# Batch 0's query and key rows in pieces of 768 bytes, turned head by head as products with the identity

### Which function is being tuned?

```python
def reference(q, k, v, mu_k, mu_r, w_k, w_v, w_r, w_in, conv_w, w_out):
    # q, k, v: (4, 8, 576, 64) f32; heads 0..3 local (0 <= i-j < 32), heads 4..7 strided (i >= j, i%32 == j%32)
    scores = np.where(masks, q @ k.transpose(0, 1, 3, 2) / 8, -1e9)
    x = (softmax(scores) @ v).transpose(0, 2, 1, 3).reshape(4, 576, 512)
    x_prev = shift_by_one_token(x)
    xk = mu_k * x + (1 - mu_k) * x_prev
    xr = mu_r * x + (1 - mu_r) * x_prev
    y = sigmoid(xr @ w_r) * (np.maximum(xk @ w_k, 0) ** 2 @ w_v)      # 512 -> 1024 -> 512
    h = np.maximum(y @ w_in, 0)                                       # 512 -> 1024
    c = conv3_over_tokens(h, conv_w)
    return (h * sigmoid(c)) @ w_out                                   # (4, 576, 512)
```

### What does the change do?

Three tokens of one head that follow one another in memory now go to one partition as a single piece of 768 bytes, where each token of each head was a piece of 256 bytes. A transfer covers two heads and all 288 tokens of the half, where it covered four heads and 96 tokens: two transfers for each of query and key, and each kind of head and half, where there were three. On TensorE a product takes one head (64 columns of weights) and every third token, and writes it with a stride of three into its half of the partitions; before, a transpose took two heads together and wrote 96 tokens side by side. The first half's turning waits for a pair's transfer, in the order queries, then keys, where it waited for a run of 96 tokens.

```diff
-            rows = sb("rows", [ROWS, 2, 2, RUNS, HG, D], stack=early)
+            rows = sb("rows", [ROWS, 2, 2, HG, RUNS, D], stack=early)
...
-            for i in range(RUNS):
-                n0 = HALF * c + ROWS * i
-                src = (q, k)[T][0, h0:h0 + HG, n0:n0 + ROWS].rearrange("h p d -> p h d")
-                eng.dma_start(rows[:, strided, T, i], src)\
-                    .then_inc(rows_loaded[strided][T] if c else runs_loaded[strided][T][i], 16)
+            for pair in range(PAIRS):
+                heads = slice(h0 + 2 * pair, h0 + 2 * pair + 2)
+                src = (q, k)[T][0, heads, HALF * c:HALF * c + HALF].rearrange("h (p i) d -> p h (i d)", i=RUNS)
+                dst = rows[:, strided, T, 2 * pair:2 * pair + 2].rearrange("p h i d -> p h (i d)")
+                eng.dma_start(dst, src)\
+                    .then_inc(rows_loaded[strided][T] if c else runs_loaded[strided][T][pair], 16)
...
+            def turn_pair(c, strided, T, pair):
+
+                for i in range(RUNS):
+                    for x in range(2):
+                        to = ps[D * x:D * x + D, BT[c][strided][T][pair], 0:HALF]
+                        to = to.rearrange("p (n i) -> p i n", i=RUNS)
+                        tr = nc.tensor.matmul(to[:, i], rows[:, strided, T, 2 * pair + x, i], ident[:, :],
+                                              start=True, stop=True)
+                tr.then_inc(rows_turned, 1)
+
...
                     for pair in range(PAIRS):
-                        for i in range(RUNS):
-                            heads = rows[:, strided, T, i, 2 * pair:2 * pair + 2].rearrange("p h d -> p (h d)")
-                            tr = nc.tensor.transpose(ps[:, BT[1][strided][T][pair], ROWS * i:ROWS * i + ROWS],
-                                                     heads, ident[:, :])
-                        tr.then_inc(rows_turned, 1)
-
-            def turn_runs(strided):
-
-                for i in range(RUNS):
-                    for T in range(2):
-                        pe.wait_ge(runs_loaded[strided][T][i], 16)
-                        for pair in range(PAIRS):
-                            if strided and i == 0 and (T or pair):
-
-                                s, at = ((q_laid, 1), (q_laid, 2), (k_laid, 1))[2 * T + pair - 1]
-                                pe.wait_ge(s, at)
-                            heads = rows[:, strided, T, i, 2 * pair:2 * pair + 2].rearrange("p h d -> p (h d)")
-                            tr = nc.tensor.transpose(ps[:, BT[0][strided][T][pair], ROWS * i:ROWS * i + ROWS],
-                                                     heads, ident[:, :])
-                            if i == RUNS - 1:
-                                tr.then_inc(rows_turned, 1)
+                        turn_pair(1, strided, T, pair)
+
+            def turn_first(strided):
+
+                for T in range(2):
+                    for pair in range(PAIRS):
+                        pe.wait_ge(runs_loaded[strided][T][pair], 16)
+                        if strided and (T or pair):
+
+                            s, at = ((q_laid, 1), (q_laid, 2), (k_laid, 1))[2 * T + pair - 1]
+                            pe.wait_ge(s, at)
+                        turn_pair(0, strided, T, pair)
```

More of the change, by code:

```diff
@@ L185, in attention_channel_mix_gated_conv @@
         rows_loaded = [[sem(f"rows_loaded_{n}_{x}") for x in "qk"] for n in ("local", "strided")]
-        runs_loaded = [[[sem(f"runs_loaded_{n}_{x}{i}") for i in range(RUNS)] for x in "qk"]
+        runs_loaded = [[[sem(f"runs_loaded_{n}_{x}{i}") for i in range(PAIRS)] for x in "qk"]
                        for n in ("local", "strided")]
@@ L646, in turn_rows @@
                 for T in range(2):
-                    pe.wait_ge(rows_loaded[strided][T], 16 * RUNS)
+                    pe.wait_ge(rows_loaded[strided][T], 16 * PAIRS)
                     if strided:
@@ L760, in _ @@
             pe.wait_ge(ident_set, 2)
-            turn_runs(False)
+            turn_first(False)
             keep_warm(WARM_SLOT)
@@ L765, in _ @@
             scores(0, 1)
-            turn_runs(True)
+            turn_first(True)
             keep_warm(WARM_SLOT)
```

### What does the profiler show before the change?

One profiled execution on the slowest core, in us unless ns is written; L12 is line 12 of the kernel. 1 busy time (PEld: TensorE's weight loads), 2 busy tenths in 40 slices (PEclk: granted clock), 3 DMA queues, 4 the chain that ended last, 5 costly groups with the idle time before them and its releaser, 6 DMA issues.

```text
span 525.0 us, 15350 instructions
## 1 busy us (share of the span) xinstructions
PE 516.4 (98%) x6202; PEld 478.9 (91%) x6202; DVE 322.9 (62%) x812; ACT 287.5 (55%) x783; POOL 114.6 (22%) x139
## 2 busy tenths in 40 slices
PE   8799999999999999999999999999999999999997
PEld 6578999999999999999999999988998899889985
DVE  5769986657657566657644745881497039707910
ACT  4389288296394592690880815751583057416720
POOL 8039972031021040140221791000000000000000
PEclk9999999999999999999999999999999999999999
DMA  9893323334243342341106136001301130010011
GB/s 194 204 278 56 72 78 62 64 91 66 68 92 62 91 69 47 82 68 41 49 2 252 45 88 210 2 0 61 110 1 32 49 110 0 35 46 0 0 40 60
DMA packets 98772, 39.07 MB, mean 74 GB/s; under 512 B 91156, under 2 KB 91284, under 8 KB 98708
## 3 DMA queue, kind: packets, MB, share of 16 engines
q1 hardware_dynamic: 94334, 33.16, 25.6%
q0 software_dynamic: 1632, 4.36, 2.5%
q10 hardware_dynamic: 2742, 0.66, 0.8%
HBM read 28.72 MB, written 9.44 MB: 73 GB/s over the span
## 4 chain that ended last, share of the span: by engine, by line
PE 98%; DVE 1%; issue 0%; ACT 0%; POOL 0%; DVEq 0%; POOLq 0%
PE ps L805 19%; PE ps L815 19%; PE ps L697 9%; PE ps L698 9%; PE ps L699 8%; PE ps L748 7%; PE ps L749 7%; PE ps L750 6%; PE ps L683 5%; PE ps L560 3%; PE ps L622 2%; PE ps L603 2%; PE ps L756 1%; PE ps L672 0%; PE ps L657 0%
## 5 line engine op out<-in xcount | busy, mean ns | idle before, releaser
L496 POOL TENSOR_TENSOR k_lo<-k,k_hi 128x288 fp32r<-128x288 f32 x64 | 59.4, 932 | 192.6 <-ACT k_hi L877 192.5
L1292 DVE SCALAR_TENSOR_TENSOR cbuf<-hbuf,cols_c,cbuf 128x576 f32<-128x576 f32 x64 | 52.4, 818 | 63.5 <-ACT cbuf L982 62.4
L748 PE MATMUL ps<-k_hi,wb_hi 128*128 128x288 f32 x256 | 76.1, 297 | 0.0
L749 PE MATMUL ps<-k_lo,wb_hi 128*128 128x288 f32 x256 | 75.5, 295 | 0.0
L750 PE MATMUL ps<-k_hi,wb_lo 128*128 128x288 f32 x256 | 75.5, 295 | 0.0
L697 PE MATMUL ps<-xk_hi,wa_hi 128*128 128x288 f32 x224 | 67.0, 299 | 0.0
L698 PE MATMUL ps<-xk_lo,wa_hi 128*128 128x288 f32 x224 | 66.1, 295 | 0.0
L699 PE MATMUL ps<-xk_hi,wa_lo 128*128 128x288 f32 x224 | 66.1, 295 | 0.0
L815 PE MATMUL ps<-wb_hi,g_hi 128*128 128x512 f32 x144 | 57.5, 399 | 0.0
L815 PE MATMUL ps<-wb_hi,g_lo 128*128 128x512 f32 x144 | 56.7, 394 | 0.0
L815 PE MATMUL ps<-wb_lo,g_hi 128*128 128x512 f32 x144 | 56.5, 392 | 0.0
(11 more groups left out here) (112 smaller groups left out, 1160.3 us busy)
## 6 DMA issues: line engine op xcount, KB each, us to landing
x2d<-x2s SPq DMA_DIRECT2D x8, 576.0 KB, 3.1
x2raw<-x2d SPq DMA_DIRECT2D x4, 1152.0 KB, 5.8
out_dram<-ob SPq DMA_DIRECT2D x16, 256.0 KB, 2.0
raw<-in_q_dram SPq DMA_DIRECT2D x96, 36.0 KB, 1.9
raw<-in_k_dram SPq DMA_DIRECT2D x96, 36.0 KB, 1.9
wk_raw<-in_moe_w_k_dram SPq DMA_DIRECT2D x4, 512.0 KB, 9.4
wv_raw<-in_moe_w_v_dram SPq DMA_DIRECT2D x4, 512.0 KB, 5.1
ws<-in_moe_w_in_dram POOLq DMA_DIRECT2D x4, 512.0 KB, 7.3
```

The lines of the kernel that those rows point to most:

```text
L496: nc.gpsimd.tensor_tensor(k2_lo[:, m], k2[:, m % K2RING], k2_hi[:, m].bitcast(F32), ALU.subtract).then_inc(k2_done, 1)
L748: nc.tensor.matmul(dst, wb_hi[:, f, cols], k2_hi[:, f, :], start=(f == 0), stop=False)
L749: nc.tensor.matmul(dst, wb_hi[:, f, cols], k2_lo[:, f, :], start=False, stop=False)
L1292: nc.vector.scalar_tensor_tensor(out=c, in0=h[:, o:o + S], scalar=conv[:, o, m:m + 1], in1=c, op0=ALU.mult, op1=ALU.add).then_inc(conv_ste ...
```

### How long did it take before?

| what | value |
|---|---|
| time, median of 3 runs | 528.0 us (527.39 to 528.87) |
| the profiled execution's span | 525.0 us |
| TensorE busy | 516.4 us (98%), weight loads 478.9 us |
| VectorE, ScalarE, GpSimd busy | 322.9, 287.5, 114.6 us |
| DMA pieces | 98772, of them 91156 under 512 bytes |
| granted TensorE clock | 1.000 |

### What happened to the run time?

The kernel now needs 2.6% more time.

The changed kernel took 541.48 us (median of 6 runs, 540.08 to 543.34) against 527.69 us (527.11 to 529.01) for the kernel before on the same chip: a ratio of 1.0258, 95% interval 1.0243 to 1.0272. It is 13.8 us slower, far outside the range of the prediction. The profiled execution took 541.24 us and has a span of 539.3 us.

A forecast was written before the change was run, and what follows sets the result against it. The prediction took TensorE's queue to bound the kernel from the first multiply on. It summed -1.1 (gap) + 0 (late batches) - 0.3 x 0.5 (early batches) to about -1 us, giving 527.0 us, range 525.6 to 530.4 us.

The forecast's parts named there:

- the prediction's smallest term: First two turning batches: query copies and one key copy overlap the turning, where 1.20 us of key copies followed; -0.3 us at most.
- the price of a plain product: Turning: 96 columns as a plain product take 0.083 us, an old turn 0.097 us, the same price; 24 cost 2.0 us in a row.
- the prediction's worst case: Turning: halves don't run together, each batch costs 1 us more, giving 530.2 us; chance of slower by over 0.3% 0.23.
- the halves of the columns run together: Turning: two heads of a pair fill different column halves; if these pair, a batch costs 1.0 to 1.2 us, as before.
- the span is TensorE's queue: From the first multiply on, TensorE's queue sets the span: PE carries 98% of the chain that ended last.
- the last value rows 1 us sooner: SyncE's queue: two issues of about 0.5 us less, so it reaches the weights and last value rows about 1 us sooner.
- the gap of 1.14 us to close: Before the strided value products, from 20.67 us: read as a wait for value rows in flight, expected to close, -1.1 us.
- The larger pieces: Key rows' queue: about 4 us of all engines went on pieces of mostly 256 bytes; larger pieces can only shorten that.
- -1.1 and -0.15 us: Terms of the sum: the closed gap, -1.1 us, and the early batches' overlap, entered as -0.3 x 0.5.

### Why was the prediction wrong?

Main cause: the change puts 144 matmul records and as many weight loads more into TensorE's stream in the first 46 us, so that the stream runs dry in places where the path depends on it: 7.7 us of pauses in the profile after, 6.6 us more than before. With only 72 small products more in the warming of the kernel before, and nothing of the change, the kernel took 541.96 us (537.3 to 547.1; the changed kernel 541.48 us), though only the first of its pauses is also one of the changed kernel's; with the new transfers alone, and transposes as before, it took 528.36 us, no different from the kernel before. The second cause is the turning's own work, about 4.2 us, and the third the clock that falls when TensorE starves.

At the start of the eight long products that end at about 57 us, the profile after is 14.4 us behind the one before (54.96 to 40.51 us), nearly all of the difference in span, 14.3 us. By its terms:

- The start: the first batch begins at 5.73 us instead of 4.89 us, 0.8 us.
- The four batches: 8.97 us in the chain (2.58 + 3 x 2.13) where they took 4.32 us, 4.6 us. Some 0.45 us of it is the first batch waiting for its transfers.
- Pauses that no semaphore explains: 2.79 + 0.52 + 4.43 = 7.7 us, where the chain before had one gap of 1.14 us, which was a wait for value rows: 6.6 us.
- The clock: the 12 long products behind the last pause took 5.37 us for 3.32 us, 2.05 us.

Together 14.1 us; the rest is small shifts both ways. One of them is the prediction's smallest term, which came true: VectorE's last key copies left the chain, 0.97 us of warming in place of 1.34 us, 0.4 us for the "0.3 at most".

**Step that failed first: the price of a plain product.** The prediction divided 7.96 us of long products by 32, got 0.249 us for a product of 288 columns, hence 0.083 us for 96, and concluded that a plain product costs what a transpose costs. The 32 are records, not products. In these traces a plain fp32 product leaves two matmul records and two weight loads, a transpose of fp32 one of each: 24 products a batch are 48 records, 12 transposes were 12. The trace before had it: xk @ w_k is eight tiles of four products for a half, 32 products, and in the first 45 us they have 64 records (line, engine, tiles, shapes, count, busy us, mean ns, idle):

```profile
L683 PE MATMUL ps<-xk_raw,wk_raw 128*128 128x288 f32 x64 | 17.4, 416 | 0.8 <-DVE xk_raw L1117 0.8
```

At 0.044 us a record a batch is 2.13 us, not 1.0 to 1.2 us. This is the +4.2 us; the prediction's worst case had the same 1 us more a batch, for another reason (halves that don't run together). The Trainium skill, "FP8 and Floating Point Precision", TensorE Precision Notes, states that true fp32 takes four passes through the array. The trace agrees in size: two records of 0.249 us for 288 columns are 0.498 us, and four streams of 288 columns at 2.4 GHz are 0.48 us.

**Right: the halves of the columns run together.** 48 narrow records took 2.13 us. With 24 records of 128 columns in their place a batch took 2.65 us. If the narrow ones had run one after another at that price, they would have taken 5.3 us. And 0.044 us is about half of the 0.083 us that 96 of 288 columns at 0.249 us come to, so two must have streamed at a time.

**The step that failed second, and cost more: "the span is TensorE's queue" was taken to mean that only its work and its waits for data matter.** The queue itself has to be brought in. In the 16 traces every pause of 0.5 us or more that no wait explains lies at one of a few matmul counts, within two: 220, 347, 473, 598, 978, 2244, 3387, on a grid of 126.5 records (the last is four records off it). No kernel pauses at all of them. In the changed kernel a packet on the instruction queue moves 2.5 to 2.9 us before TensorE goes on. In a kernel with the products in the second half only, the breaks at 978 and 2244 were found as expected from another kernel with as many records more; it took 537.06 us where its work alone comes to 530. There, 76 useless small products that moved these two counts out of the bursts brought the median down to 534.60 us. The Trainium skill, "Runtime: NRT & Kernel Launch", section Instruction fetch mechanics, describes refills of 16 KiB, 256 instructions, by a DMA queue of the sequencer's own, and calls the cost of a crossing mostly hidden. The grid agrees with the 256 instructions (126.5 records with their weight loads make 253, which leaves some for TensorE's waits). "Mostly hidden" holds for most crossings: the 6202 records of the kernel before cross some 49 times, by this step, with one pause of 0.5 us or more among them. It doesn't hold for all: in the changed kernel one cost 4.43 us.

**Why a crossing costs much or nothing.** Two things are seen to bear on it. First, what the DMA engines are doing: with w_k's 2 MB issued later, the first packet moved about 4 us earlier and the pause fell from 2.79 us to 0.34 us. With w_v's and w_r's transfers held back the pause of 4.43 us was gone, but that is only in part the packet, which moved 2.3 us sooner; TensorE, at half clock, also came there 2.5 us later. With both groups held TensorE came 0.9 us sooner than in the changed kernel and paused 0.69 us. Second, where it falls. A pause of 3.11 us among the warming products cost nothing (528.36 us), since the first softmax was the longer path; the changed kernel's 2.79 us stood inside the strided scores, which the softmax needs. Far from the first weights' transfers, a burst of 176 small products uses a block in 1.4 us, and two crossings in one burst gave pauses of 1.1 to 2.3 us. In the kernel with the products in the second half only, the first of two such crossings was at 51.91 us, the packet moved at 52.55 us and TensorE went on at 54.84 us: 2.9 us for a block, where the burst needs the next after 1.4 us.

**The clock.** While TensorE stood still for 4.43 us the granted clock fell from full (2.4 GHz) to half (1.2 GHz), and stayed there for some microseconds after it went on. The windows of the kernel after (us, PE busy, ..., PEclk, DMA share, GB/s):

```profile
28.00:30.00 2.00, 0.01 (x1) 0.00 (x0) 0.00 (x0) 0.00 (x0) 0.00 (x0) 1.00 1.09 396
30.00:32.00 2.00, 0.00 (x0) 0.00 (x0) 0.00 (x0) 0.00 (x0) 0.00 (x0) 0.65 1.11 285
32.00:34.00 2.00, 1.56 (x12) 1.22 (x12) 0.98 (x3) 0.88 (x3) 0.00 (x0) 0.50 0.95 124
34.00:36.00 2.00, 2.00 (x6) 1.43 (x5) 1.97 (x5) 0.00 (x0) 0.00 (x0) 0.50 0.21 52
```

This adds 2 us to a pause of 4.4 us here, and 2 us within the next 8 long products after the pause of 2.33 us in the kernel with 12 plain products of 128 columns a batch (4.21 us, where the same 8 take 2.21 us with transposes). The spread of single times, 533 to 542 us for the kernel with the old transfers and the new products, is of the size that one or two such pauses with their slow stretch make; that it is they was not shown, since only one of these executions was profiled.

**The transfers.** The prediction expected SyncE to reach the last value rows 1 us sooner, the gap of 1.14 us to close, and 1.1 us to be won. The gap was what it said, a wait for these rows: they landed at 21.72 us and the products began at 21.81 us. And they were issued sooner, at 8.5 instead of 9.7 us. But they landed no sooner: at 21.59 us with the new transfers alone, at 23.11 us in the changed kernel. The gap is not seen there because TensorE came later, at 23.9 and 27.0 us. Nor was there much to earn: with these rows issued ahead of w_k in the kernel before, the products no longer waited, and it took 1.0020 of the time before (1.0004 to 1.0035). In its profiled execution a later start and a pause on the grid stand against the gain. The larger pieces did move more: from 1 to 9 us 1.70 MB with the transfers alone, for 1.50 MB before. But each transfer carries 144 KB for 96 KB and lands later after its issue (q rows 6.2 us for 3.9 us in the first 30 us), and the first batch started later, not sooner. (The prediction's own terms, -1.1 and -0.15 us, give 526.8 us rather than its 527.0; nothing hangs on it.)

Open: what sets the moment at which a packet moves. For the packet behind 347 records the delay after TensorE crossed that count was 7.5 us in the changed kernel, with the DMA engines full; 4.85 us in both kernels with w_v and w_r held, in one of them with the engines 5% busy; and 0.6 us in the kernel with the new products and the old transfers, with the engines over 80% busy. So the transfers in flight are a part of it, and not the whole. Single executions differ as well: two kernels that are the same up to 26 us (the products in the second half only, with and without the padding) paused 2.07 and 0.72 us among the warming products. No version tried beats the kernel before. The best of the changed kernel, with both groups of weights held, took 535.06 us, and had traded two pauses for one of 2.33 us farther on. Whole-pair transposes of the new layout with the right heads weren't tried, nor were transposes of single heads into half of the partitions. The Trainium skill, "TensorEngine Tiling (Array Packing)", Restrictions, lists fp32 transpose mode as one of the things that column tiling disables; no run here shows it.

### What carries over to other kernels?

Count a change on TensorE in instructions as well as in columns, above all near the start of a kernel and beside large transfers: a plain fp32 product is two matmuls and two weight loads, and a transpose is one of each. When a profile shows idle time called "issue" in the middle of one line's products, count the records ahead of it; if several such pauses lie on one grid, suspect that the stream is short of instructions. What helped here was to move a crossing to another place (76 products more) or to issue large loads later; fewer records by themselves only moved the pauses. A kernel whose crossings lie in harmless places can lose 1% from 13 products fewer, as this one did.

### What did the runs show of the hardware?

- Small edits with no work in them moved the time by as much as the whole change: 72 small products more made 541.96 us (537.3 to 547.1) of 527.92 us, and 13 warming products fewer made 533.33 us.
- A single instruction packet can be late by many microseconds while all DMA engines are busy with weights: after the crossing at 22.4 us in the changed kernel it moved at 29.9 us, and TensorE, VectorE and ScalarE stood still from 28.0 to 32.4 us. That they are busy is not all of it: with the engines 5% busy the same packet still took 4.85 us.
- Pieces of 768 bytes moved more bytes for a nanosecond of engine time than pieces of 256, but not three times as many: from 4 to 7 us, 1330 pieces, 837 of them larger than 512 bytes, took 107.8% of sixteen engines' time for 0.74 MB, and 2611 small ones 131.5% for 0.64 MB, 14 and 10 bytes a nanosecond. From 1 to 4 us, with 684 of 734 pieces the larger ones, it is 17 and 14.
- A plain product with 128 columns of weights and 96 streamed columns took 0.110 us a record (two records to a product); with 64 columns of weights, two side by side, it took 0.044 us a record.
